# Reordered chunk steps, four-piece copies and moved set-up work in a fused linear-attention and two-MLP kernel

## The diff under test

In the lists, A1 of chunks 1, 2, 4 and 5 of the loop follows A2 and G of the chunk before at once, instead of after a K tile; in FIRST, A1 of chunk 4 and A2 of chunks 4 and 5 move by one tile and E of chunks 3 to 5 moves. The features of `xT` are laid out in another order, with `mu`, `w_k` and `w_r` reordered on the host to match, so that ScalarE copies a chunk in four pieces. Both alpha loads of a chunk are issued before its query and key loads. Zeroing of `raw[2]` moves from VectorE to GpSimd, and the splitting of first-MLP weights moves to other steps; the first V tile waits for each part of `w_v` by itself. Half of one `add_to_outs` moves ahead of the last `hidden`. All engines mark a branch hint.

```diff
-FRONT = [("R", 0), ("A1", 3), ("D", 4), ("E", 4), ("R", 1), ("R", 2), ("A2", 3), ("G", 3), ("K", 0), ("K", 1), ("A1", 4),
-         ("D", 5), ("E", 5), ("K", 2), ("K", 3), ("A2", 4), ("G", 4), ("K", 4), ("A1", 5), ("K", 5), ("K", 6), ("A2", 5),
+FRONT = [("R", 0), ("A1", 3), ("D", 4), ("E", 4), ("R", 1), ("R", 2), ("A2", 3), ("G", 3), ("A1", 4), ("K", 0), ("D", 5), ("E", 5),
+         ("K", 1), ("K", 2), ("A2", 4), ("G", 4), ("A1", 5), ("K", 3), ("K", 4), ("K", 5), ("A2", 5), ("K", 6),
...
-        ("D", 2), ("E", 2), ("K", 9), ("A2", 0), ("G", 0), ("K", 10), ("A1", 1), ("K", 11), ("D", 3), ("E", 3), ("K", 12),
-        ("A2", 1), ("G", 1), ("K", 13), ("A1", 2), ("K", 14), ("K", 15), ("A2", 2), ("G", 2), ("Q", 15),
+        ("D", 2), ("E", 2), ("K", 9), ("A2", 0), ("G", 0), ("A1", 1), ("K", 10), ("K", 11), ("D", 3), ("E", 3), ("K", 12),
+        ("A2", 1), ("G", 1), ("A1", 2), ("K", 13), ("K", 14), ("K", 15), ("A2", 2), ("G", 2), ("Q", 15),
...
-         ("R", 1), ("X", 4), ("R", 2), ("X", 5), ("D", 4), ("A2", 3), ("G", 3), ("K", 0), ("K", 1), ("A1", 4), ("D", 5),
-         ("K", 2), ("K", 3), ("A2", 4), ("G", 4), ("K", 4), ("A1", 5), ("K", 5), ("K", 6), ("K", 7), ("A2", 5), ("Q", 7),
-         ("E", 3), ("X", 6), ("X", 7), ("X", 8), ("E", 4), ("V", 0), ("X", 9), ("X", 10), ("X", 11), ("E", 5), ("V", 1)]
+         ("R", 1), ("X", 4), ("R", 2), ("X", 5), ("D", 4), ("A2", 3), ("G", 3), ("K", 0), ("K", 1), ("K", 2), ("A1", 4), ("D", 5),
+         ("K", 3), ("E", 3), ("A2", 4), ("G", 4), ("K", 4), ("A1", 5), ("K", 5), ("K", 6), ("K", 7), ("Q", 7), ("A2", 5),
+         ("E", 4), ("X", 6), ("X", 7), ("X", 8), ("E", 5), ("V", 0), ("X", 9), ("X", 10), ("X", 11), ("V", 1)]
...
-HIGH_STEPS = {("A1", 2): (0, 1, 2), ("X", 2): (3, 4, 5), ("K", 1): (6, 7), ("K", 2): (8, 9), ("K", 3): (10,), ("K", 4): (11,),
-              ("K", 5): (12,), ("K", 6): (13,)}
-LOW_STEPS_DVE = {("G", 1): (0, 1, 2), ("X", 2): (3, 4, 5), ("K", 7): tuple(range(6, 14))}
+HIGH_STEPS = {("A1", 2): (0, 1, 2, 3), ("A2", 1): (4,), ("X", 2): (5,), ("K", 1): (6, 7), ("K", 2): (8, 9), ("K", 3): (10,),
+              ("K", 4): (11,), ("K", 5): (12,), ("K", 6): (13,)}
+LOW_STEPS_DVE = {("G", 1): (0, 1, 2), ("G", 2): (3,), ("X", 2): (4, 5), ("Q", 7): tuple(range(6, 14))}
-WEIGHTS_FOR = {("R", 0): (0, GD), ("K", 0): (1, GD), ("V", 0): (2, GF), ("X", 9): (2, GF)}
+WEIGHTS_FOR = {("R", 0): (0, GD), ("K", 0): (1, GD), ("X", 9): (2, GF)}
...
+def group_rows(g):
+    return [(0, PE2 * g, PE2), (PE2, PE2 * GD + (P - PE2) * g, P - PE2)]
...
                         sp.dma_start(alpha_rows(raw[i])[rows], qka[b, c, a, :, 2]).then_inc(alpha_in[i], 16)
+                    for a in (1, 0):
+                        rows = slice(64 * a, 64 * a + D)
                         sp.dma_start(raw[i][rows, 0:QK], qka[b, c, a, :, 0:2].rearrange("r k p t -> r (k p t)"))\
...
+                    nc.gpsimd.memset(raw[2][32:64, 0:QK], 0.0).then_inc(raw2_zeros, 1)
+                    pool.wait_ge(raw2_zeros, 1)
+                    nc.gpsimd.memset(alpha_rows(raw[2])[32:64], 1.0).then_inc(raw2_zeros, 1)
...
-                    for m, (p, r0, rows, g, q0) in enumerate(PIECES):
-                        last = nc.scalar.activation(xT[q0:q0 + rows, g, 1 + c * CH:1 + (c + 1) * CH],
-                                                    y_bank(b, c)[r0:r0 + rows, p * CH:(p + 1) * CH], ACT.Copy)
+                    y, cols = y_bank(b, c), slice(1 + c * CH, 1 + (c + 1) * CH)
+                    nc.scalar.activation(xT[0:PE2, :, cols], y[0:PE2, 0:GD * CH].rearrange("r (p t) -> r p t", p=GD), ACT.Copy)
+                    for g in range(GD):
+                        rows = P - PE2
+                        last = nc.scalar.activation(xT[PE2:P, g, cols], y[g * rows:(g + 1) * rows, GD * CH:NP * CH], ACT.Copy)
...
                         if kind == "V":
                             x_hi, x_lo = src[0][:, k, :], src[1][:, k, :]
+                            if isinstance(moe, int) and n == 0:
+                                pe.wait_ge(w_lo_done[2], [part[1] for part in LAND if part[0] is wv].index(k) + 1)
...
+                add_to_outs(NH - 2 - LAG, range(GD))
                 hidden(NH - 1)
                 if attends:
-                    places.append(pe.mark_branch_hint_location())
-                for i in range(NH - 2 - LAG, NH):
+                    places[pe.engine] = pe.mark_branch_hint_location()
+                add_to_outs(NH - 2 - LAG, range(GD, 6))
+                for i in range(NH - 1 - LAG, NH):
                     add_to_outs(i)
...
-        for eng in (nc.sync, nc.gpsimd, nc.scalar, nc.vector):
-            eng.br_lt(verdict[eng.engine], 1, on_true="general_path", on_false="end_path")
-        nc.tensor.br_lt(verdict[nc.tensor.engine], 1, on_true="general_path", on_false="end_path").branch_hint(places[0])
+        for eng in (nc.sync, nc.gpsimd, nc.scalar, nc.vector, nc.tensor):
+            eng.br_lt(verdict[eng.engine], 1, on_true="general_path", on_false="end_path").branch_hint(places[eng.engine])
```

More of the change, by code:

```diff
@@ L76 @@
 QUARTERS, DQ = 4, D // 4
-PIECES = [(0, 0, 96, 0, 0), (1, 0, 32, 0, 96), (1, 32, 32, 1, 0), (1, 64, 32, 1, 32),
-          (2, 0, 64, 1, 64), (2, 64, 32, 2, 0), (3, 0, 32, 2, 32), (3, 32, 32, 2, 64), (3, 64, 32, 2, 96)]
+def group_rows(g):
+    return [(0, PE2 * g, PE2), (PE2, PE2 * GD + (P - PE2) * g, P - PE2)]
 def build(nc, qka, v, mu, w_k, w_v, w_r, w_in, w_out, conv, plain, out, x2_dram, x_general):
@@ L127, in row @@
         return t[:, :, :].rearrange("r p t -> r (p t)")
-    XT_GENERAL = 16 * GD
+    XT_GENERAL = 16 * 2 * GD
     def network(tag, attends, in_range, y_out, x_attended=None):
@@ L282, in network @@
             raw0_zeros = attention("raw0_zeros")
+            raw2_zeros = attention("raw2_zeros")
             below_done = attention("below_done")
@@ L357, in take_verdict @@
             def take_verdict(eng):
+                if eng.engine not in places:
+                    places[eng.engine] = eng.mark_branch_hint_location()
                 eng.wait_ge(range_done, 1)
@@ L376, in load @@
                             sp.wait_ge(raw0_zeros, 1)
+                            if c == 2:
+                                sp.wait_ge(raw2_zeros, 2)
                         rows = slice(64 * a, 64 * a + D)
                         sp.dma_start(alpha_rows(raw[i])[rows], qka[b, c, a, :, 2]).then_inc(alpha_in[i], 16)
+                    for a in (1, 0):
+                        rows = slice(64 * a, 64 * a + D)
                         sp.dma_start(raw[i][rows, 0:QK], qka[b, c, a, :, 0:2].rearrange("r k p t -> r (k p t)"))\
@@ L392, in attended @@
                     for g in range(GD):
-                        sp.dma_start(xT[:, g, 1:1 + S], x_attended[b, g]).then_inc(xT_done, 16)
+                        for row, feature, rows in group_rows(g):
+                            sp.dma_start(xT[row:row + rows, g, 1:1 + S],
+                                         x_attended[b].rearrange("g p s -> (g p) s")[feature:feature + rows])\
+                              .then_inc(xT_done, 16)
                 if attends:
@@ L400, in _ @@
                             weights(wr)
-                        if c == 3:
                             weights(wk)
@@ L468, in _ @@
                     last.then_inc(consts, 1)
+                    pool.wait_ge(consts, 4)
+                    nc.gpsimd.memset(raw[2][32:64, 0:QK], 0.0).then_inc(raw2_zeros, 1)
+                    pool.wait_ge(raw2_zeros, 1)
+                    nc.gpsimd.memset(alpha_rows(raw[2])[32:64], 1.0).then_inc(raw2_zeros, 1)
+                    pool.wait_ge(raw2_zeros, 2)
                     for t in probs:
@@ L726, in _ @@
                     for r in raw:
-                        if r is not raw[0]:
+                        if r is raw[1]:
                             nc.vector.memset(r[32:64, 0:QK], 0.0)
-                        nc.vector.memset(alpha_rows(r)[32:64], 1.0)
+                        if r is not raw[2]:
+                            nc.vector.memset(alpha_rows(r)[32:64], 1.0)
                         nc.vector.memset(r[:, QK:RAW:GAP], 0.0).then_inc(gaps, 1)
@@ L1070, in hidden, with add_to_outs @@
                         last.then_inc(h_ps, 1)
-                def add_to_outs(i):
+                def add_to_outs(i, tiles=range(6)):
                     b, k = divmod(i, GF)
@@ L1078, in add_to_outs @@
                     pe.wait_ge(g_lo, i + 1)
-                    for n in range(6):
+                    for n in tiles:
                         half, g = n // GD, n % GD
@@ L1091, in add_to_outs @@
                             last.then_inc(o_ps, 1)
-                    if k < GF - 1:
+                    if k < GF - 1 and n == 5:
                         last.then_inc(o_step, 1)
@@ L1210, in _ @@
                                              axis=AX).then_inc(chain, 1)
-    verdict, places = {}, []
+    verdict, places = {}, {}
     with ExitStack() as outer:
@@ L1241 @@
```

(7 more changed lines are left out.)

## What the kernel has to compute

```python
def attention(q, k, v, alpha):          # a decaying linear attention, step by step
    for t in range(S):
        state = alpha[:, :, t, :, None] * state + k[:, :, t, :, None] * v[:, :, t, None, :]
        y[:, :, t] = einsum('bhd,bhde->bhe', q[:, :, t], state)

x = y.transpose(0, 2, 1, 3).reshape(B, S, 384)
x_prev = x shifted by one step
xk = mu_k * x + (1 - mu_k) * x_prev
xr = mu_r * x + (1 - mu_r) * x_prev
x2 = sigmoid(xr @ w_r) * (relu(xk @ w_k) ** 2 @ w_v)
h = relu(x2 @ w_in)
gate = sigmoid(conv_w[0] * h[t-1] + conv_w[1] * h[t] + conv_w[2] * h[t+1])
out = (h * gate) @ w_out
```

## Where the time went without the edit

| what | value |
|---|---|
| time, median of three runs | 590.8 us |
| time of the profiled execution | 589.49 us |
| its span in the trace | 585.3 us |
| TensorE matmul busy | 569.2 us (97%) |
| VectorE busy | 440.1 us (75%) |
| ScalarE busy | 362.2 us (62%) |
| GpSimd busy | 35.7 us (6%) |
| granted clock of TensorE, mean | 0.999 of full speed |

### Its profile

How to read it: one execution, slowest core, us unless ns; L and a number is a source line. 1 busy time by engine, 2 the same in 40 slices (tenths; PEclk the granted TensorE clock), 3 DMA queues, 4 the chain that set the end, 5 groups by cost and what they waited for, 6 DMA issues and landing times.

```text
span 585.3 us, 11072 instructions
## 1 busy us (share of the span) xinstructions
PE 569.2 (97%) x3796; PEld 556.0 (95%) x3796; DVE 440.1 (75%) x675; ACT 362.2 (62%) x794; POOL 35.7 (6%) x44
## 2 busy tenths in 40 slices
PE   7999889999999999999999999999999999999997
PEld 6898889999999999999999999999999999999987
DVE  8989779867699957789956765868668667766665
ACT  3686767656567656567666556656656646746644
POOL 4101001000001000002000000000000000000000
PEclk9999999999999999999999999999999999999999
DMA  9970085232304232305210033600201202001102
GB/s 167 257 198 1 1 186 141 62 102 62 82 27 114 60 101 60 78 30 111 64 60 0 0 101 131 215 15 0 82 15 67 82 1 82 1 1 39 43 1 84
DMA packets 29079, 42.79 MB, mean 73 GB/s; under 512 B 3568, under 2 KB 21360, under 8 KB 29040
## 3 DMA queue, kind: packets, MB, share of 16 engines
q1 hardware_dynamic: 25584, 37.58, 24.9%
q10 hardware_dynamic: 3456, 4.72, 2.2%
HBM read 32.85 MB, written 9.44 MB: 72 GB/s over the span
## 4 chain that ended last, share of the span: by engine, by line
PE 57%; DVE 17%; ACT 14%; issue 6%; ACTq 0%; DVEq 0%
PE ps_mm L104 13%; PE ps_mm L106 12%; PE ps_mm L105 12%; DVE cv L866 5%; DVE cv L869 5%; DVE gate L875 5%; ACT cv L610 5%; PE ps_scores L984 4%; ACT gate L617 4%; PE ps_y L1012 3%; PE ps_y L1013 3%; PE ps_y L1011 3%; ACT h L601 2%; PE ps_update L1001 2%; PE ps_knat L990 2%
## 5 line engine op out<-in xcount | busy, mean ns | idle before, releaser
L527 ACT ACTIVATE xT<-ps_y 32x128 f32<-32x128 f32 (+2 forms) x207 | 55.9, 270 | 39.2 <-PE ps_y L1013 37.1
L104 PE MATMUL ps_mm<-xm_k,wk 128*128 128x384 f32 x192 | 67.6, 352 | 0.0
L104 PE MATMUL ps_mm<-sqs,wv 128*128 128x384 f32 x192 | 65.2, 339 | 1.9 <-DVE wv L853 1.5
L106 PE MATMUL ps_mm<-sqs,wv 128*128 128x384 f32 x192 | 64.5, 336 | 0.0
L106 PE MATMUL ps_mm<-xm_k,wk 128*128 128x384 f32 x192 | 64.5, 336 | 0.0
L105 PE MATMUL ps_mm<-sqs,wv 128*128 128x384 f32 x192 | 64.5, 336 | 0.0
L105 PE MATMUL ps_mm<-xm_k,wk 128*128 128x384 f32 x192 | 64.5, 336 | 0.0
L617 ACT ACTIVATE gate<-cv 128x768 f32<-128x768 f32 (+1 forms) x33 | 27.3, 827 | 59.6 <-DVE cv L869 55.7
L819 DVE TENSOR_TENSOR sq<-relu 128x384 f32<-128x384 f32 x64 | 35.3, 552 | 38.3 <-ACT relu L670 36.7
L824 DVE TENSOR_TENSOR sqs<-sq,sqs 128x384 fp32r<-128x384 f32 x64 | 45.4, 709 | 11.8 <-ACT sqs L551 11.0
L881 DVE TENSOR_TENSOR gs<-gate,gs 128x768 fp32r<-128x768 f32 (+1 forms) x33 | 30.8, 934 | 28.9 <-ACT gs L623 28.9
(11 more groups left out here) (142 smaller groups left out, 1579.4 us busy)
## 6 DMA issues: line engine op xcount, KB each, us to landing
raw<-in_qka SPq DMA_DIRECT2D x48, 192.0 KB, 4.1
vz<-in_v SPq DMA_DIRECT2D x24, 288.0 KB, 3.5
raw<-in_qka SPq DMA_DIRECT2D x48, 96.0 KB, 3.9
x_scratch<-rs ACTq DMA_DIRECT2D x24, 192.0 KB, 1.9
x<-x_scratch SPq DMA_DIRECT2D x12, 384.0 KB, 4.4
out_y<-ys SPq DMA_DIRECT2D x24, 192.0 KB, 2.1
sq_landing<-in_w_k SPq DMA_DIRECT2D x3, 512.0 KB, 4.9
stage<-in_w_in SPq DMA_DIRECT2D x3, 512.0 KB, 5.4
```

The lines of the kernel that those rows point to most:

```text
L104: nc.tensor.matmul(out_ap, w_hi, x_hi, start=first, stop=False)
L106: return nc.tensor.matmul(out_ap, w_lo, x_hi, start=False, stop=last)
L527: last = nc.scalar.activation(xT[q0:q0 + rows, g, 1 + c * CH:1 + (c + 1) * CH], y_bank(b, c)[r0:r0 + rows, p * CH:(p + 1) * CH], ACT.Copy)
```

## On the chip

Change in run time: -1.0%.

The changed kernel takes 584.46 us (584.17 to 584.54) against 590.83 us of the kernel before: ratio 0.9895, interval 0.9867 to 0.9923. The profiled execution takes 584.47 us with a span of 580.0 us, against 589.49 and 585.3 us before. The two differences, 6.4 us of the medians and 5.3 us of the spans, are not the same thing: in part of the executions of the kernel before TensorE's granted clock falls for a short stretch, which the profiled one does not show; the experiments come back to it.

A forecast was written before the change was run, and what follows sets the result against it. It took TensorE to set the pace in the loop and second MLP, with winnable waits nearly all in the first batch and its loop entry. Seven gains, 0.5+1.4+0.9+1.0+1.2+0.5+0.3, sum to 5.8 us: 585.0 us, range 581.5 to 588.8.

The forecast's parts named there:

- with a wait for each part of `w_v`, the first V tile saves 1.4 us: First V tile: its 1.5 us wait for the w_v splits shrinks by 1.4 us, starting at the first split.
- the backlog at the loop's entry shrinks by 1.2 us: Loop's entry: the 2.2 us wait behind the gated values shrinks by 1.2 us through shorter copies and earlier excess steps.
- shorter copies buy nothing in the loop: Loop: TensorE sets the pace, busy 79.90 of 80.00 us, so shorter copies by themselves gain nothing there.
- joining outputs and scores saves 0.5 us: Loop: a chunk's outputs joined to the next chunk's scores save matmul changes and split tiles, 12 in three turns, 0.5 us.
- the feared new waits: Loop: bunched probabilities, squares and late splits add about 2 us per chunk pair, giving 593 us; slower by over 0.3%: 0.05.
- the start gains 1.0 us: Second scores: the 1.7 us wait shrinks by 1.0 us, with alpha loads first and two memsets off VectorE.
- the scores of chunk 4 gain 0.9: Chunk 4, before the scores: the K tile put ahead covers the 1.3 us wait for late queries, net gain 0.9 us.
- filling the wait before the last hidden block gives 0.5 us: Before the last hidden block: tiles due later fill the 1.0 us wait but delay the closing chain slightly, 0.5 us gained.
- the branch hints 0.3: Branch hints marked on the engines: 0.3 us gained.

## Looking back

### Why the time came out near the prediction, and which steps were wrong

**The main cause.** Of the 5.3 us between the two traced spans, 3.1 come from a chain of ScalarE and VectorE at the end of batch 0 that became shorter, with TensorE made able to follow it. From the last output products of batch 0 to the tile that waits at the loop's entry it was 20.0 us and is 17.0. The copies in four pieces are 1.2 us of that: with nine pieces put back alone, the wait at the entry rose from 0.28 to 1.48 us. One excess step (summing what alpha has over its range) less on the chain is 1.1 us: with the excess steps put back alone, the wait rose to 1.40 us and the span from 580.0 to 581.1. The rest is the split of a square that moved ahead (0.43 us in the timeline) and about 0.4 us in shorter gaps; these were only read from the traces. The second source is the copies again, in the loop: 1.1 us in all. The third, 1.1 us, lies ahead of the last output products of batch 0 and was not taken apart; beside another trace of the old start it is 0.6 us.

**The step: with a wait for each part of `w_v`, the first V tile saves 1.4 us.** This was right only beside the other parts. Put alone into the kernel before, it left the time as it was (1.0011, interval 0.9989 to 1.0033): the wait of 1.55 us went and 1.17 us came up one tile earlier than the old wait of 2.2. Taken out of the changed kernel it cost 1.8 us of span. The prediction added waits of one engine; in the kernel before, the chain of the other two engines ends last at the loop's entry, whatever TensorE saves ahead of it. The tile also starts at the third split and not at the first, because its first step reads the part that is split third; hence the 0.45 us that is left.

**The step: the backlog at the loop's entry shrinks by 1.2 us.** The mechanism, copies and excess steps on ScalarE, was right. The term was too small: the chain lost 3.1 us, and TensorE could take that up because the V tile no longer held it. Together with the V tile's 1.4 the prediction had 2.6 us, so the sum of the two was nearer than either.

**The step: shorter copies buy nothing in the loop.** This step was wrong, and it is the one that the busy share hid. TensorE was busy 79.90 of 80.00 us, yet in each turn one matmul began 0.27 us late and the next 0.12 us late, since the last square's split stood behind nine copies on ScalarE. A turn takes 87.6 us instead of 88.0, and three turns make the 1.1 us. Nine pieces put back into the changed order cost 2.3 us behind the loop's entry.

**The step: joining outputs and scores saves 0.5 us.** With the loop's old order put back alone, the span was 580.0 us, the same as with the new one. This part of the change is worth nothing measurable. It is no harm either, with the short copies: the feared new waits did not come.

**The steps: the start gains 1.0 us, the scores of chunk 4 gain 0.9.** The last products of the outputs of batch 0 came 1.1 us earlier, where 1.9 was forecast for the two together. At chunk 4 the wait of 1.34 us gave way to two later ones of 0.49 and 0.17. The first tile of the first MLP starts at 33.5 us instead of 34.2; but the old code, in the trace with only the V tile's wait edited, started it at 33.7, with 0.37 us of waiting at the second scores in place of the 1.67 that the prediction counted on, and had the last products at 66.77 us. These scores started at 15.80 and 15.32 us with the old code and at 15.51 with the new, so nothing shows that they come earlier. So the gain at the start is 0.2 to 0.7 us, and that of both together 0.6 to 1.1. Neither part was undone by itself.

**The steps: filling the wait before the last hidden block gives 0.5 us, the branch hints 0.3.** Neither shows. The last two hidden blocks and what follows on TensorE take 20.8 us before and after; the wait of 0.96 us turned into two at the closing products:

```profile
568.84 0.41 PE L105 MATMUL ps_knat<-gs,wo 128*128 128x384 f32 x1 [0.36 <-DVE gs L899]
572.98 0.41 PE L105 MATMUL ps_knat<-gs,wo 128*128 128x384 f32 x1 [0.78 <-DVE gs L899]
```

The time outside the span is 4.2 us before and 4.5 after in the profiled executions, and over all of them 3.6 to 4.5 before and 3.3 to 4.5 after. This too was only read, and the hints were not tried by themselves.

**The clock.** The measured 6.4 us holds about 1.1 to 1.6 us that is no schedule. At full clock the spans are 584.8 to 585.3 against 579.9 to 580.2 (one of 581.0), and the times 588.4 to 589.5 against 583.6 to 584.6; the kernel before was 590.57 to 592.41 in the first comparison, where its executions at a mean clock of 0.993 to 0.997 lie (590.0 to 592.4). That those carried the dip is inferred from the times. The prediction's 5.8 us fell between the schedule's 4.8 to 5.3 and the measured 6.4. That it came so near is in good part luck: what it missed (the longer gain on the chain, the loop) and what was not earned (joins, closing tiles and hints, 1.3 us, and about 1 us at the start) nearly balanced, and the clock added the rest.

**What the busy shares hid.** A copy of 128 columns takes 0.27 us and one of 384 takes 0.49, and merging them paid although ScalarE was busy for 62% of the span, since the copies stood on a chain. The Trainium skill, "Perfetto Trace Analysis", section "Optimizing Scalar/DVE Operations", says that each operation of ScalarE has a fixed cost and that grouping can help if the engine is saturated: the trace agrees on the cost and differs on the condition. TensorE lost starts inside a window in which it was busy for 79.90 of 80.00 us. The Trainium skill, in the same page's section "Identifying the Most-Contended Engine", warns that TensorE's busy share is no good measure of how near it is to its limit; the trace agrees.

### What to carry to other kernels

Before waits of one engine are added up, ask of each what ends last if it is removed; here the first of two waits was worth nothing while a chain of other engines ended behind it, and 1.8 us once that chain was shorter; what prices such waits is the time from the chain's first to its last point. An engine that is busy for 62% can still be the limit wherever its program order puts long work ahead of a short operation that the full engine needs. Where an engine looks full, compare the starts of equal neighbouring instructions: what is lost there stands in no list of waits.

### What the runs showed of the hardware

TensorE's granted clock fell after waits that look small. In the trace of the kernel before with only the V tile's wait edited, in stretches of 4 us (window, length, busy us of TensorE, its weight loads, VectorE, ScalarE and GpSimd, granted clock, DMA share, GB/s):

```profile
80.00:84.00 4.00, 2.83 (x17) 2.51 (x16) 2.85 (x6) 3.23 (x8) 0.00 (x0) 1.00 0.99 213
84.00:88.00 4.00, 1.83 (x11) 1.51 (x10) 3.65 (x5) 0.97 (x4) 1.19 (x1) 1.00 1.05 233
88.00:92.00 4.00, 4.00 (x26) 3.33 (x25) 3.65 (x6) 2.50 (x7) 1.19 (x1) 0.53 0.86 216
92.00:96.00 4.00, 4.00 (x16) 4.00 (x15) 0.82 (x3) 1.56 (x4) 0.00 (x0) 0.62 0.02 5
```

TensorE was busy for 2.83 and 1.83 us of 4.00, and then ran at about half of full speed, the 1.2 GHz level, for most of two stretches; two K tiles there took 4.9 us instead of 3.2. The span is 587.9 us where executions of the same kernel at full clock have 584.8, so the fall behind the two waits of 1.17 and 2.17 us cost 3.1 us. The kernel before, with a stretch of 1.84 us busy of 4.00 behind a full one, did not fall there in its profiled execution; 13 of 36 others have a mean clock of 0.993 to 0.997, and where in the run it fell in them was not traced. The changed kernel has no such stretch at the loop's entry: from 80 to 84 us TensorE is busy for 3.72 of 4.00. The Trainium skill, "TensorE: Matmul & The Clock Gate", section "HAM oscillation — how this bites in real kernels", describes such a fall after waits, with the next work starting at the lower level; the rows agree.

The start varies from one execution to the next though nothing that acts there was edited: the first tile of the first MLP started at 34.2 and 33.7 us with the old loads, and with the new ones at 33.5, at 34.4 where the clock had fallen early, and at 34.8 where VectorE waited for late loads. Parts of the change that act there cannot be priced from one trace each.
